# The last dense tiles of a two-stage mixture of experts: order of copy, square and score, and added products by the identity

### What does this kernel compute?

```python
def _moe_ref(x, w_gate, w1, w2):            # dense: N, D, E, F = 1536, 384, 8, 1024
    P = np.exp(logits)                      # then 8 rounds of row and column normalising
    for e in range(E):
        h = np.maximum(x @ w1[e], 0.0)
        out += P[:, e:e + 1] * (h @ w2[e])

def _moe2_ref(x, expert_emb, tau, w1, w2):  # routed
    xn = x / (np.linalg.norm(x, axis=-1, keepdims=True) + 1e-06)
    en = expert_emb / (np.linalg.norm(expert_emb, axis=-1, keepdims=True) + 1e-06)
    logits = xn @ en.T / tau
    expert_idx = np.argmax(logits, axis=1)
    # gate_w: softmax probability of the chosen expert
    for e in range(E):
        mask = expert_idx == e
        out[mask] = gate_w[mask, None] * (np.maximum(x[mask] @ w1[e], 0.0) @ w2[e])
```

### What does the change do?

Three things are done in the last dense expert and at the start of the routed stage. For tiles 8 to 11 ScalarE copies the turned columns first and squares the tile after it. The score of a tile stands behind the fourth of the next tile's eight groups of products (f is 3) and no longer behind the sixth (f is 5). And TensorE gets products of the identity by a buffer whose results nobody reads, 16 in all around the last tile's steps, and 3 at the start of the routed stage, ahead of its first transposes.

```diff
                 for t in range(2 * GT, TT):
                     ready(ACT.Sqrt, 2 * (t - 2 * GT))
+                    columns(t)
                     square(t)
-                    columns(t)
                     roots(unit_of(t))
...
-                        if f == 5 and j >= 1:
+                        if f == 3 and j >= 1:
                             score(t - 1)
                 rank(unit_of(TT - 2))
+                keep_clock(1)
                 turn_tile(TT - 1)
+                keep_clock(2)
                 score(TT - 1)
+                keep_clock(2)
                 rank(unit_of(TT - 1))
+                keep_clock(11)
+
+            def keep_clock(n):
+
+                pe.wait_ge(s_sh, 3)
+                for _ in range(n):
+                    pe.matmul(hid[0][:, 0:256], ident[:, :], filler[:, 0:256], start=True, stop=True, skip_group_check=True)
...
+    WARM = 3
...
             pe.matmul(acc[1][:, 0:E], ones[:, :], seen_all[:, :], start=True, stop=True).then_inc(s_tot, 1)
+            for _ in range(WARM):
+                pe.matmul(acc[0][:, 0:256], ident[:, :], filler[:, 0:256], start=True, stop=True)
             pe.wait_ge(s_read, 1)
             turn_x(0, 0)
```

### Where does the old version spend its time?

How to read it: one execution, slowest core, us unless ns; L and a number is a source line. 1 busy time by engine, 2 the same in 40 slices (tenths; PEclk the granted TensorE clock), 3 DMA queues, 4 the chain that set the end, 5 groups by cost and what they waited for, 6 DMA issues and landing times. The chain is left out here.

```text
span 1199.2 us, 18480 instructions
## 1 busy us (share of the span) xinstructions
PE 1149.2 (96%) x6930; PEld 1030.1 (86%) x6930; DVE 505.2 (42%) x949; ACT 448.3 (37%) x926; POOL 244.5 (20%) x247
## 2 busy tenths in 40 slices
PE   6898989999999999999999999999999995999997
PEld 4777769899999998999999899999999894999997
DVE  5777556212222222212222222212222353999996
ACT  4665352212212211221221122122123473888884
POOL 5544262202201210220221121022022210100001
PEclk8988799999999999999999999999999997999999
DMA  9752043140050041005005002200300303999991
GB/s 187 143 73 31 2 157 116 34 151 1 1 186 1 1 140 47 1 2 184 1 1 185 2 1 98 88 1 1 105 1 1 133 34 115 390 364 363 360 362 57
DMA packets 106982, 123.41 MB, mean 103 GB/s; under 512 B 52745, under 2 KB 95406, under 8 KB 106912
## 3 DMA queue, kind: packets, MB, share of 16 engines
q1 hardware_dynamic: 104928, 117.65, 31.2%
q0 software_dynamic: 1984, 4.75, 1.0%
HBM read 98.37 MB, written 25.39 MB: 103 GB/s over the span
## 5 line engine op out<-in xcount | busy, mean ns | idle before, releaser
L973 DVE SCALAR_TENSOR_TENSOR h_lo<-hid,h_hi 128x512 fp32r<-128x512 f32 x168 | 116.1, 691 | 497.9 <-ACT h_hi L836 497.9
L836 ACT ACTIVATE h_hi<-hid 128x512 fp32r<-128x512 f32 x168 | 100.6, 599 | 547.6 <-PE hid L1131 547.6
L794 POOL TENSOR_TENSOR w_lo<-raw,w_hi 128x384 fp32r<-128x384 f32 x128 | 131.2, 1026 | 643.8 <-ACT w_hi L828 643.8
L1144 PE MATMUL acc<-w_hi,h_hi 128*128 128x384 f32 x736 | 249.6, 339 | 0.0
L1144 PE MATMUL acc<-w_hi,h_lo 128*128 128x384 f32 x736 | 249.3, 339 | 0.0
L1144 PE MATMUL acc<-w_lo,h_hi 128*128 128x384 f32 x736 | 248.6, 338 | 0.0
L1131 PE MATMUL hid<-x_hi,w_hi 128*128 128x512 f32 x576 | 227.9, 396 | 0.6 <-issue 0.6
L1131 PE MATMUL hid<-x_hi,w_lo 128*128 128x512 f32 x576 | 227.5, 395 | 0.0
L1131 PE MATMUL hid<-x_lo,w_hi 128*128 128x512 f32 x576 | 227.3, 395 | 0.0
L1144 PEld LDWEIGHTS acc<-w_lo,h_hi 128*128 128x128 f32 x736 | 138.1, 188 | 8.6
L1144 PEld LDWEIGHTS acc<-w_hi,h_hi 128*128 128x128 f32 x736 | 138.1, 188 | 7.8
(11 more groups left out here) (251 smaller groups left out, 1441.4 us busy)
## 6 DMA issues: line engine op xcount, KB each, us to landing
raw<-in_moe_w SPq DMA_DIRECT2D x54, 1536.0 KB, 9.1
rows<-filler SPq DMA_DIRECT2D x8, 2328.0 KB, 16.4
m_x<-rows SPq DMA_DIRECT2D x19, 194.0 KB, 4.8
spread_w<-in_w SPq DMA_DIRECT2D x16, 144.0 KB, 4.4
spread_r<-in_r SPq DMA_DIRECT2D x16, 144.0 KB, 3.8
spread_k<-in_k SPq DMA_DIRECT2D x16, 144.0 KB, 3.9
v_sb<-in_v SPq DMA_DIRECT2D x16, 144.0 KB, 4.2
out_y<-m_y,m_token POOLq DMA_INDIRECT x19, 7.1
```

What stands on the lines that cost most here:

```text
L794: pool.tensor_tensor(lo[q][m][:, a:b], raw[m][:, a:b], hi[q][m][:, a:b].bitcast(F32), ALU.subtract).then_inc(s_wlo, 1)
L836: act.activation(h_hi[st % HB][:, :], hid[st % HB][:, :], ACT.Relu).then_inc(s_hhi, 1)
L973: dve.scalar_tensor_tensor(h_lo[st % HB][:, :], hid[st % HB][:, :], 0.0, h_hi[st % HB][:, :].bitcast(F32), ALU.max, ALU.subtract).then_inc ...
L1144: mm = pe.matmul(acc[j][:, 0:DM], a[st % HB][:, j * P:(j + 1) * P], b[q][1][:, f * DM:(f + 1) * DM], start=(f == 0 and x == 0), stop=(f == ...
```

### How fast was the old version?

| what | before |
|---|---|
| profiled execution, us | 1200.96 |
| its span, us | 1199.2 |
| PE busy | 1149.2 us, 96% |
| DVE busy | 505.2 us, 42% |
| ACT busy | 448.3 us, 37% |
| POOL busy | 244.5 us, 20% |
| mean granted TensorE clock | 0.975 |

### What did the forecast say?

TensorE is full up to the dense-to-routed seam, then idles behind short steps at reduced clock; 2.0 (first group), 0.4 (transposes) and 0.4 (rank products) make about 2.8 us. Likeliest 2.5 us less: 1200.0 us, range 1197.3 to 1203.0.

### What happened to the run time?

About level: a run takes 0.32% less time than it did.

The changed kernel takes 1198.34 us (median of 20 runs, 1195.58 to 1202.52), the kernel before 1202.08 us (20 runs, 1199.86 to 1207.68). The ratio is 0.9968, with a 95% interval of 0.9956 to 0.9979: 3.7 us less. The prediction said 1200.0 us, range 1197.3 to 1203.0.

The account below looks back on a forecast made before the run.

Parts of the forecast that it names:

- the first routed group: First 18 routed products on TensorE: 6.50 us against 4.46 for the second group, so 2.0 us to save at full clock.
- What is won in the seam stays won: After the second routed group TensorE never waits until the tail, so time won in the first group is kept.
- About 2.0 us from the first group, 2.8 in all, 2.5 likeliest: Dense-to-routed seam: first routed group gives 2.0 us, full clock throughout about 2.8 us, likeliest saving 2.5 us.
- the last rank products: End of the dense block: 0.59 and 0.57 us instead of 0.39 and 0.37; 0.4 us on the path to the scatter.
- the first routed transposes: Three transposes before the first routed group: 0.87 us instead of the later 0.49, so 0.4 us to save.
- The new order gives nothing, gain and loss cancel: ScalarE, last dense tiles: square root waits for copy and square; the copy's wait cancels VectorE's 0.56 us wait for the score.
- The eleven last products just fit between the last rank and the first tile's read: Dense block's end: eleven products, some 0.4 us each, just fit from about 998 to 1002.9 us at full clock.
- The gap behind the three products of the routed stage may let the clock fall: Routed stage's start: some 2 us with only transposes may let the clock fall again for part of the first group.
- The strongest way to the other side: Clock falls before the last score; eleven products at half clock end near 1006 us, delay the block's end 3 us: 1205.

Follow-up runs that it names:

- the change, again: The changed kernel unaltered, run and profiled a second time against the kernel before: 1198.92 us (12 runs), ratio 0.997, interval 0.9951 to 0.999.

### Why was the prediction right?

**The main cause.** The products by the identity keep TensorE's clock at full through the end of the dense block and, in the executions where it lasts, through the first group of 18 routed products. With the change the stretch from the transposes of tile 8 to the second routed group took 38.01 us in one profiled execution and 39.98 in another, against 40.27 and 40.52 in two executions of the kernel before. With the products alone and the old order it took 37.62 us; with the new order alone 40.85. I call this stretch the seam. The greater part comes at the first routed group: 4.48 us at full clock, 6.50 and 6.75 in the kernel before. By whole times the case is weaker: the new order alone took 1201.47 us and the products alone 1199.23, against 1202.18 of the kernel before, and the intervals of both ratios hold 1 (0.9972 to 1.0006 and 0.9958 to 1.0003). The seam accounts for up to 2.3 us of the 3.7 measured.

**What is won in the seam stays won: right.** From the second routed group to the end all eight profiled executions took 183.5 or 183.6 us, whatever the seam took.

**About 2.0 us from the first group, 2.8 in all, 2.5 likeliest: right in size.** The products alone won 2.65 us in the seam (40.27 less 37.62): 0.29 up to the read of the first tile, 0.33 from there to the first group, and 2.03 from the first group to the second. The prediction's terms for the same were 0.4 (the last rank products), 0.4 (the first routed transposes) and 2.0 (the first routed group).

**The new order gives nothing, gain and loss cancel: mis-sized.** It costs about 0.4 us. Up to the read of the first tile the new order took 27.85 us where the old took 27.48 (without the products), and 27.60 where the old took 27.19 (with them). The prediction said that the new order gives nothing, because the square root stands behind both the copy and the square either way. It does, but it also waits for the sum that the square leaves, and in the old order the copy ran while that sum was read out. The timeline of ScalarE of the kernel before, at tile 9:

```profile
981.93 0.51 ACT L855 ACTIVATE t_sq<-x_tok 128x384 f32<-128x384 f32 x1
982.35 0.18 ACT L855 ACTIVATION_READ_ACCUMULATOR t_sq<-x_tok 128x1 f32 x1
982.44 0.46 ACT L874 ACTIVATE x_cols<-hid 128x384 f32<-128x384 f32 x1
982.81 0.18 ACT L860 ACTIVATE root<-ssq 128x1 f32<-128x1 f32 x1
```

And of the changed kernel, first profile:

```profile
982.56 0.46 ACT L874 ACTIVATE x_cols<-hid 128x384 f32<-128x384 f32 x1
982.93 0.51 ACT L855 ACTIVATE t_sq<-x_tok 128x384 f32<-128x384 f32 x1
983.34 0.18 ACT L855 ACTIVATION_READ_ACCUMULATOR t_sq<-x_tok 128x1 f32 x1
983.56 0.20 ACT L860 ACTIVATE root<-ssq 128x1 f32<-128x1 f32 x1
```

The root starts 0.88 us behind the first of the two in the old order and 1.00 in the new, 0.12 us more. What follows stands behind the root: VectorE's scaling and the choice, and on ScalarE the table loads and the next tile. So the loss adds up. Counted from the transposes of tile 8, the choice for tiles 8, 9, 10 and 11 starts at 3.82, 9.73, 15.63 and 20.74 us before, and at 3.83, 9.86, 15.91 and 21.07 us in the first profile of the change. For tile 8 the 0.56 us of VectorE's wait for the score and the square's later start do cancel, as forecast; the later tiles do not.

**The eleven last products just fit between the last rank and the first tile's read: right in length, and whether they cost a tenth or two is open.** They took 0.45 us each and not 0.4, and ended 0.25 us ahead of the start of the read. That read started 2.66 us behind the end of the last scatter's issue in the first profile of the change, and 2.50 to 2.71 us behind it in the three profiled executions without these products. But in all five profiled executions with them the read started 0.23 to 0.31 us behind their end, so they may be what the block's end waits for. If so, the price is some 0.2 us at most, by the shortest of these times without them; no kernel with the products had fewer than eleven.

**The gap behind the three products of the routed stage may let the clock fall: it may.** The clock fell in one of two profiled executions of the change, for 3.4 us inside the first group. In that execution the seam lost nearly all of its gain: of the 1.97 us by which it was longer than in the other, 1.54 lie in the group (6.02 us against 4.48) and 0.42 in the read of the first tile (2.88 us against 2.46). The longer read also made TensorE idle 1.20 us ahead of the transposes and not 0.78. So a longer gap went with the fall, but two executions don't show that it made it. With five products in place of the three, and two more behind the transposes, the group took 4.48 us in the one execution profiled, which the changed kernel reached without them. Leaving the three out made the idle time 2.27 us; the clock then fell ahead of the group, which took 6.92 us, and the median was that of the kernel before (ratio 0.9998, in a comparison in which the change was not timed). The Trainium skill, page "TensorE: Matmul & The Clock Gate", section "Part 1: The HAM clock gate", says that the throttled state is the default and activity releases it, and that the moment of the switch varies from run to run because the monitor does not start with the kernel. The traces agree that activity releases it: in the kernel before the granted clock was 0.50 from 995 us on, through a stretch in which TensorE did little (2.07 us of work from 995 to 1000), and 1.00 again from 1012 us, inside the first group, which began at 1007.53. They don't bear out the default: the granted clock reads 1.00 ahead of TensorE's first product, at 6.83 us. On the moment they can't decide, since the two executions of the change had different gaps.

**The strongest way to the other side did not come.** It wanted the clock to fall ahead of the last score, and the eleven products at half clock, ending near 1006 us. The clock stood at full through the dense block's end in every profile with the sixteen.

**Where the measured 3.7 us and the seam's 2.3 differ.** The change won 3.7 us by medians (20 runs) and 3.3 us in a second comparison (12 runs against 35), and the seam shows 2.26 us at its best. The rest is not explained by anything the change does. The start of the transposes of tile 8 lay anywhere from 971.75 to 981.20 us in eight executions, with the same instructions ahead of it, and the two profiles of the changed kernel differ by 4.3 us there. The kernel before, timed against itself, gave a ratio of 1.0023 with an interval of 1.0004 to 1.0042, and medians 1.8 us apart. So a difference of 1 to 2 us between medians lies within what equal kernels show. The forecast of 2.5 us fits what the seam shows; that the medians came out at 3.7 is not to its credit, and by what these traces show about 1.4 us of it may be luck of the draw. How often the clock falls in the first group of the changed kernel stays open, since only two of its executions were profiled; so does what filling that gap would bring, since its median (1200.11 us) came out above that of the change although its seam was as short.

### What carries over to other kernels?

Where TensorE idles for microseconds between two full stretches, price the seam by comparing the same group of products on either side of it (here 6.50 against 4.46 us); products that nobody reads, put where the engine would wait anyway, win that back, as long as they reach close enough to the group that needs the clock (with 2.27 us of idle time ahead of the transposes the clock fell ahead of the group, with 1.20 inside it, with about 0.8 not at all, one or two executions each). On a chain of short steps through ScalarE, leave an independent operation between one that sums and one that reads the sum. When a change is worth 0.2%, cut several traces at the same instructions, and time the kernel against itself before believing a tenth of a per cent.

### What did the runs show of the hardware that I had not expected?

The granted clock in the first stage, the linear attention, differs from execution to execution of equal code, and with it the start of all that follows. Busy time by window of the kernel before, first profile, in the first 165 us:

```profile
0.00:165.00 165.00, 135.88 (x1731) 113.24 (x1731) 110.38 (x189) 89.32 (x277) 77.59 (x76) 0.89 0.48 79
```

Of the change, again (span 1193.3 us):

```profile
0.00:165.00 165.00, 134.69 (x1739) 113.25 (x1740) 110.91 (x191) 89.25 (x277) 79.89 (x77) 0.93 0.50 81
```

Of the kernel with the new order alone (span 1205.6 us):

```profile
0.00:165.00 165.00, 142.57 (x1707) 120.56 (x1708) 105.49 (x183) 84.44 (x266) 73.38 (x72) 0.83 0.47 79
```

A mean clock of 0.93, 0.89 and 0.83 goes with tile 8 at 971.75, 975.41 and 981.20 us. The whole scatter of 9.5 us is over three times what the change can win, and nearly all of it is there before the dense experts begin. One instruction just ahead of them, in the timelines of TensorE of the earliest and the latest of the three (in the kernel before it starts at 162.46):

```profile
159.41 1.16 PE L607 MATMUL logits<-ident,gate_rows 8*128 8x8 f32 x12
```
```profile
168.70 1.16 PE L607 MATMUL logits<-ident,gate_rows 8*128 8x8 f32 x12
```

From there to tile 8 all eight executions took 812.3 to 813.3 us, so at most 1 us of the scatter arises later. Behind 165 us and up to the last dense tiles the granted clock reads 1.00. In the first 165 us TensorE was busy for 135 to 143 us, with many short products and waits between them. That the clock makes the scatter is not shown: a mean of 0.84 and one of 0.83 went with 976.35 and 981.20 us.
